# Half-row input matmuls of two chunks paired on the array's two halves, and the work ordered in groups of four chunks

## The chip, the cores and the metric

The kernel runs on one core of one Trainium2 chip. The metric is the device time of one execution in microseconds; the median of three runs of the kernel before is 2363.09 us (2362.44 to 2365.78). The profile shows one execution, whose span from the first to the last instruction is 2360.8 us.

## The reference

The input is x with 4 x 4096 tokens of 192 features. A causal convolution of 7 taps, with a softmax over the taps of each of 8 heads, is followed by two feed-forward layers:

```
w = softmax(weight)                      # 8 heads, 7 taps
x = conv(x, w)                           # 16384 tokens x 192
h = x @ w_in_a                           # 192 x 2048
g = max(h, 0) ** 2
x = g @ w_out_a                          # 2048 x 192
h = x @ w_in_b
out = max(0.01 * h, h) @ w_out_b         # float32
```

## The kernel before, in words

Features stand on partitions and tokens on the free axis. The 16,384 tokens are cut into 32 tiles of 512. Layer A's product of a tile and layer B's product of a tile are each a *phase* of 16 *chunks* of 128 hidden features; phases of A and B alternate, 64 in all.

Every matmul takes operands rounded to a shorter format (fp32r), so that each float32 value is held as a rounded part (hi) and what the rounding left (lo), and a product is built of hi x hi, lo x hi and hi x lo. The 192 input features are 128 plus a *rest* of 64. The tile `in_rest` holds the rest's hi on partitions 0 to 63 and its lo on 64 to 127; `win_rest_hi` holds the rest rows of the weights' hi twice, so one matmul (L222) gives hi x hi and hi x lo together. `win_rest_lo` holds the weights' lo twice as well (L221): its first 64 rows give lo x hi, the product that is needed, and the other 64 give lo x lo.

TensorE (PE) issues for each chunk `up`, five matmuls into one of four PSUM banks `h_ps` (L218 to L222), and `down`, five matmuls from `g_hi` and `g_lo` into the sums `y_ps` and `y_rest_ps` (L236 to L241). `up` runs LAG = 3 chunks ahead of `down`, one chunk of each in turn; near the end of a phase it takes the first chunks of the next phase. ScalarE (ACT) copies `h_ps` to `act` (L290) and rounds `g` to `g_hi` (L298); VectorE (DVE) makes `g` (L452 in A, L454 in B) and `g_lo` (L459). Each of these queues is written out by hand, in program order, with semaphores. Into them are put, after given chunks of a phase, side steps: ACT's `leave_psum` (L324, L329: the finished sums of the phase before), its `split_hi` (L310, L313: the hi of the next input), DVE's convolution taps (L427, L431), `add_rest` (L469) and `split_lo` (L439, L442). POOL makes the lo parts of the weights at the start, quarter by quarter (L381 to L389). The sync queue loads weights and x and stores the output.

The waits that matter here: `up` waits for `act_ready` of the chunk four before (its PSUM bank is free), `down` for `g_hi_ready` and `g_lo_ready` of its chunk, the first `up` of a phase for the split input.

Of the kernel before, what the change touches and what calls it, by code (L numbers as in the profile page):

```python
# [29 lines left out]
P = 128  # L30
TILE = 512
LAG = 3
RING = LAG + 1
ACT_RING = 2
WARM_UP = 20
# [3 lines left out]
def build(nc, x, taps, w_in, w_out, out):  # L39
# [7 lines left out]
    QC = CHUNKS // QUARTERS  # L47
    assert width == TAPS - 1 + TILE and 2 * REST == P and CHUNKS % RING == 0 and tiles >= 4

    with ExitStack() as ctx:  # L50
# [42 lines left out]
        act = sb("act", [P, ACT_RING, TILE])  # L93
        g = sb("g", [P, RING, TILE])
        g_hi = sb("g_hi", [P, RING, TILE], F32R)
        g_lo = sb("g_lo", [P, RING, TILE], F32R)

# [64 lines left out]
        def _(sp):  # L162
# [4 lines left out]
            def load_quarter(q):  # L167
                s, m = q % 2, q // QUARTERS
                cols = slice(q % QUARTERS * QC * P, (q % QUARTERS + 1) * QC * P)
                if q >= 2:  # L170
                    sp.wait_ge(w_lo_ready, 4 * (q - 1))
# [33 lines left out]
        def _(pe):  # L205
            def up(m, c, n, tile, first=False, last=False):

                f = slice(c * P, (c + 1) * P)
                h = h_ps[c % RING][:, :]
                i, before = source(m, tile, last)  # L210
                if first and c % QC == 0:
                    pe.wait_ge(w_lo_ready, 4 * (c // QC) + 2)
                if c == 0:
                    pe.wait_ge(in_hi_ready[i], 2 * before + 2)
                    pe.wait_ge(in_lo_ready[i], 2 * before + 2)
                if c >= RING or not first_phase(n, c):
                    pe.wait_ge(act_ready, n - RING + 1)
                nc.tensor.matmul(h, win_lo[m][:, f], in_hi[i][:, :], start=True, stop=False)  # L218
                nc.tensor.matmul(h, win_hi[m][:, f], in_hi[i][:, :], start=False, stop=False)  # L219
                nc.tensor.matmul(h, win_hi[m][:, f], in_lo[i][:, :], start=False, stop=False)  # L220
                nc.tensor.matmul(h, win_rest_lo[m][:, f], in_rest[i][:, :], start=False, stop=False)  # L221
                nc.tensor.matmul(h, win_rest_hi[m][:, f], in_rest[i][:, :], start=False,  # L222
                                 stop=True).then_inc(h_ready, 1)

            def down(m, c, n, tile, first=False, last=False):

                w_hi, w_rest, w_lo = (wout[m][:, c, k * P:(k + 1) * P] for k in range(3))
                hi, lo = g_hi[:, c % RING, :], g_lo[:, c % RING, :]
                main, rest = sums(m, tile, last)
                begin, end = c == 0, c == CHUNKS - 1  # L230
                if first and c % QC == 0:
                    pe.wait_ge(w_lo_ready, 4 * (c // QC) + 4)
                if c == 0 and emptied(m, tile, last):
                    pe.wait_ge(*emptied(m, tile, last))
                pe.wait_ge(g_hi_ready, n + 1)
                nc.tensor.matmul(main, w_lo, hi, start=begin, stop=False)  # L236
                nc.tensor.matmul(rest, w_rest, hi, start=begin, stop=False)  # L237
                pe.wait_ge(g_lo_ready, n + 1)
                nc.tensor.matmul(rest, w_rest, lo, start=False, stop=end)  # L239
                nc.tensor.matmul(main, w_hi, lo, start=False, stop=False)  # L240
                nc.tensor.matmul(main, w_hi, hi, start=False, stop=end).then_inc(down_done, 1)  # L241

            def phase(m, n0, tile, then=None, first=False, last=False):


                for c in range(CHUNKS):
                    ahead = c + LAG
                    if ahead < CHUNKS:
                        up(m, ahead, n0 + ahead, tile, first, last)
                    elif then:  # L250
                        then(ahead - CHUNKS, n0 + ahead)
                    down(m, c, n0 + c, tile, first, last)


            pe.wait_ge(w_hi_ready, 1)
            for _ in range(WARM_UP):
                nc.tensor.matmul(y_ps[A][:, :], win_hi[A][:, 0:P], win_hi[A][:, 0:QC * P], start=True, stop=True)
            for c in range(LAG):
                up(A, c, c, 0, first=True)
            phase(A, 0, 0, lambda c, n: up(A, c, n, 1), first=True)  # L260
            phase(A, CHUNKS, 1, lambda c, n: (pe.wait_ge(w_lo_ready, 8 * QUARTERS),
                                              up(B, c, n, 0)))
            with pe.Fori(0, tiles - 2) as t:
                n0 = 2 * CHUNKS * t + 2 * CHUNKS
                phase(B, n0, t, lambda c, n: up(A, c, n, t + 2))
                phase(A, n0 + CHUNKS, t + 2, lambda c, n: up(B, c, n, t + 1))
            n0 = 2 * CHUNKS * (tiles - 1)
            phase(B, n0, tiles - 2, lambda c, n: up(B, c, n, tiles - 1, last=True))
            phase(B, n0 + CHUNKS, tiles - 1, last=True)
# [3 lines left out]
        def _(sc):  # L273
# [11 lines left out]
            def activate(m, c, n):  # L285

                sc.wait_ge(h_ready, n + 1)
                if c >= ACT_RING or not first_phase(n, c):
                    sc.wait_ge(g_ready, n - ACT_RING + 1)
                nc.scalar.activation(act[:, c % ACT_RING, :], h_ps[c % RING][:, :],  # L290
                                     ACT.Relu if m == A else ACT.Copy).then_inc(act_ready, 1)

            def round_hi(c, n):

                sc.wait_ge(g_ready, n + 1)
                if c >= RING or not first_phase(n, c):
                    sc.wait_ge(down_done, n - RING + 1)
                nc.scalar.activation(g_hi[:, c % RING, :], g[:, c % RING, :], ACT.Copy).then_inc(g_hi_ready, 1)  # L298

            def split_hi(m, tile, left=None, last=False):  # L300
# [72 lines left out]
        def _(gp):  # L373
            for q in range(2 * QUARTERS):
# [11 lines left out]
                gp.wait_ge(w_hi_ready, 3 * q + 3)  # L386
                nc.gpsimd.tensor_tensor(wout[m][:, chunks, 2 * P:2 * D], stage_out[s][:, :, 0:P],  # L387
                                        wout[m][:, chunks, 0:P].bitcast(F32), ALU.subtract).then_inc(w_lo_ready, 1)
# [5 lines left out]
        def _(ve):  # L394
# [39 lines left out]
            def split_lo(m, tile, last=False):  # L434

                main, rest = (conv, conv_rest) if m == A else (y[A], y_rest[A])
                i, before = source(m, tile, last)
                ve.wait_ge(in_hi_ready[i], 2 * before + 1)
                nc.vector.tensor_tensor(in_lo[i][:, :], main[:, :], in_hi[i][:, :].bitcast(F32),  # L439
                                        ALU.subtract).then_inc(in_lo_ready[i], 1)  # L440
                ve.wait_ge(in_hi_ready[i], 2 * before + 2)
                nc.vector.tensor_tensor(in_rest[i][REST:P, :], rest[:, :], in_rest[i][0:REST, :].bitcast(F32),  # L442
                                        ALU.subtract).then_inc(in_lo_ready[i], 1)

            def nonlinear(m, c, n):

                ve.wait_ge(act_ready, n + 1)
                if c >= RING or not first_phase(n, c):
                    ve.wait_ge(g_lo_ready, n - RING + 1)
                a, out_g = act[:, c % ACT_RING, :], g[:, c % RING, :]  # L450
                if m == A:
# [4 lines left out]
            def rounded_off(c, n):  # L456

                ve.wait_ge(g_hi_ready, n + 1)
                nc.vector.tensor_tensor(g_lo[:, c % RING, :], g[:, c % RING, :], g_hi[:, c % RING, :].bitcast(F32),  # L459
                                        ALU.subtract).then_inc(g_lo_ready, 1)  # L460
# [84 lines left out]
```

## Time and profile before

| what | value |
|---|---|
| median of 3 runs | 2363.09 us |
| profiled execution, span | 2360.8 us |
| PE busy | 2334.7 us, 99%, 10,260 matmuls |
| PE weight loads busy | 1928.3 us, 82% |
| DVE busy | 1741.3 us, 74% |
| ACT busy | 1297.4 us, 55% |
| TensorE clock granted, mean | 0.998 |
| DMA moved | 32.86 MB |

The page carries no separate time for the profiled execution beyond its span. PE is matmul and PEld the weight load that precedes each matmul and runs beside the one before. A matmul's own duration is longer than the distance to the next one, since matmuls are pipelined, so the distance between starts is what a matmul costs in a row of them.

### The profile page before, as it was taken

To read this page: it belongs to the slowest core of one execution; us is meant where nothing else is said; L and a number is where in the kernel's file an instruction comes from. 1 tells how busy PE (TensorE), PEld (TensorE's weight loads), DVE (VectorE), ACT (ScalarE), POOL (GpSimd) and SP (SyncE) were. 2 spreads that over 40 slices of the span, in tenths; PEclk is the share of its full clock that TensorE was granted. 3 is DMA by queue.
4 is the path that set the end of the run, shared out by engine and by line. 5 is a ranking of instruction groups with operands and counts; after the bars stand their busy time and mean duration, and the time that the engine had idled before them with its cause. 6 is when DMAs were issued, how large, how long until landed. Compare 5 with 4: busy or idle time off the path is not lost.

```text
span 2360.8 us, 33130 instructions
## 1 busy us (share of the span) xinstructions
PE 2334.7 (99%) x10260; PEld 1928.3 (82%) x10260; DVE 1741.3 (74%) x2697; ACT 1297.4 (55%) x2331; POOL 59.7 (3%) x36
## 2 busy tenths in 40 slices
PE   6999999999999999999999999999999999999999
PEld 4788888888888888888888888888888888888887
DVE  8777777677777777777777767777777777777765
ACT  5555555555555555555555555555555555555554
POOL 7200000000000000000000000000000000000000
PEclk9999999999999999999999999999999999999999
DMA  3100000000000000000000000000000000000000
GB/s 107 39 14 13 0 13 13 13 13 10 4 13 13 13 13 0 13 13 13 13 0 13 13 13 13 13 0 13 13 13 13 0 13 13 13 13 4 10 7 14
DMA packets 21152, 32.86 MB, mean 14 GB/s; under 512 B 2705, under 2 KB 6801, under 8 KB 21137
## 3 DMA queue, kind: packets, MB, share of 16 engines
q1 hardware_dynamic: 20992, 32.66, 4.7%
q8 instruction: 8, 0.13, 0.0%
q14 instruction: 8, 0.06, 0.0%
q10 hardware_dynamic: 144, 0.01, 0.0%
HBM read 20.08 MB, written 12.58 MB: 14 GB/s over the span
## 4 chain that ended last, share of the span: by engine, by line
PE 96%; DVE 1%; issue 1%; ACT 0%; DMA 0%; POOL 0%; SPq 0%; ACTq 0%
PE y_rest_ps L239 10%; PE y_ps L241 10%; PE y_ps L240 10%; PE y_ps L236 10%; PE y_rest_ps L237 10%; PE h_ps L222 10%; PE h_ps L221 10%; PE h_ps L220 10%; PE h_ps L219 10%; PE h_ps L218 10%; DVE g_lo L459 0%; DMA stage_out<-w_out_a 0%; DVE g L452 0%; DVE conv_rest L431 0%; POOL win_lo L381 0%
## 5 line engine op out<-in xcount | busy, mean ns | idle before, releaser
L290 ACT ACTIVATE act<-h_ps 128x512 f32<-128x512 f32 x1024 | 612.3, 598 | 1022.9 <-PE h_ps L222 1015.9
L459 DVE TENSOR_TENSOR g_lo<-g,g_hi 128x512 fp32r<-128x512 f32 x1024 | 706.5, 690 | 0.1
L452 DVE TENSOR_TENSOR g<-act 128x512 f32<-128x512 f32 x512 | 362.8, 709 | 425.9 <-ACT act L290 424.9
L298 ACT ACTIVATE g_hi<-g 128x512 fp32r<-128x512 f32 x1024 | 638.0, 623 | 18.0 <-DVE g L452 17.8
L454 DVE SCALAR_TENSOR_TENSOR g<-act 128x512 f32<-128x512 f32 x512 | 353.1, 690 | 182.7 <-ACT act L290 179.9
L239 PE MATMUL y_rest_ps<-g_lo,wout 128*128 128x512 f32 x1024 | 399.8, 390 | 9.7 <-DVE g_lo L459 9.7
L218 PE MATMUL h_ps<-in_hi,win_lo 128*128 128x512 f32 x1024 | 399.0, 390 | 1.0 <-DVE in_rest L442 1.0
L236 PE MATMUL y_ps<-g_hi,wout 128*128 128x512 f32 x1024 | 398.7, 389 | 0.8 <-ACT g_hi L298 0.8
L241 PE MATMUL y_ps<-g_hi,wout 128*128 128x512 f32 x1024 | 398.9, 390 | 0.0
L221 PE MATMUL h_ps<-in_rest,win_rest_lo 128*128 128x512 f32 x1024 | 398.9, 390 | 0.0
L220 PE MATMUL h_ps<-in_lo,win_hi 128*128 128x512 f32 x1024 | 398.8, 390 | 0.0
L219 PE MATMUL h_ps<-in_hi,win_hi 128*128 128x512 f32 x1024 | 398.8, 389 | 0.0
L240 PE MATMUL y_ps<-g_lo,wout 128*128 128x512 f32 x1024 | 398.7, 389 | 0.0
L222 PE MATMUL h_ps<-in_rest,win_rest_hi 128*128 128x512 f32 x1024 | 398.7, 389 | 0.0
L237 PE MATMUL y_rest_ps<-g_hi,wout 128*128 128x512 f32 x1024 | 398.6, 389 | 0.0
L239 PEld LDWEIGHTS y_rest_ps<-g_lo,wout 128*128 128x128 f32 x1024 | 192.4, 188 | 53.8 <-DVE g_lo L459 14.2
L218 PEld LDWEIGHTS h_ps<-in_hi,win_lo 128*128 128x128 f32 x1024 | 192.5, 188 | 41.4 <-POOL wout L387 1.4
L236 PEld LDWEIGHTS y_ps<-g_hi,wout 128*128 128x128 f32 x1024 | 192.4, 188 | 41.2 <-ACT g_hi L298 1.2
L220 PEld LDWEIGHTS h_ps<-in_lo,win_hi 128*128 128x128 f32 x1024 | 192.5, 188 | 40.2
L222 PEld LDWEIGHTS h_ps<-in_rest,win_rest_hi 128*128 128x128 f32 x1024 | 192.5, 188 | 40.1
L221 PEld LDWEIGHTS h_ps<-in_rest,win_rest_lo 128*128 128x128 f32 x1024 | 192.4, 188 | 40.0
L237 PEld LDWEIGHTS y_rest_ps<-g_hi,wout 128*128 128x128 f32 x1024 | 192.4, 188 | 40.0
(41 smaller groups left out, 1276.5 us busy)
## 6 DMA issues: line engine op xcount, KB each, us to landing
x_raw<-x_tiles SPq DMA_DIRECT2D x32, 259.0 KB, 2.9
out_tiles<-y SPq DMA_DIRECT2D x32, 256.0 KB, 2.0
x_raw_rest<-x_tiles SPq DMA_DIRECT2D x32, 129.5 KB, 2.9
out_tiles<-y_rest SPq DMA_DIRECT2D x32, 128.0 KB, 2.3
stage_out<-w_out_a SPq DMA_DIRECT2D x4, 384.0 KB, 5.0
stage_out<-w_out_b SPq DMA_DIRECT2D x4, 384.0 KB, 4.2
stage_in<-w_in_a SPq DMA_DIRECT2D x4, 256.0 KB, 3.5
stage_rest<-w_in_a SPq DMA_DIRECT2D x8, 128.0 KB, 3.8
```

The source lines that it names most:

```text
L218: nc.tensor.matmul(h, win_lo[m][:, f], in_hi[i][:, :], start=True, stop=False)
L219: nc.tensor.matmul(h, win_hi[m][:, f], in_hi[i][:, :], start=False, stop=False)
L220: nc.tensor.matmul(h, win_hi[m][:, f], in_lo[i][:, :], start=False, stop=False)
L221: nc.tensor.matmul(h, win_rest_lo[m][:, f], in_rest[i][:, :], start=False, stop=False)
L222: nc.tensor.matmul(h, win_rest_hi[m][:, f], in_rest[i][:, :], start=False, stop=True).then_inc(h_ready, 1)
L236: nc.tensor.matmul(main, w_lo, hi, start=begin, stop=False)
L237: nc.tensor.matmul(rest, w_rest, hi, start=begin, stop=False)
L239: nc.tensor.matmul(rest, w_rest, lo, start=False, stop=end)
L240: nc.tensor.matmul(main, w_hi, lo, start=False, stop=False)
L241: nc.tensor.matmul(main, w_hi, hi, start=False, stop=end).then_inc(down_done, 1)
L298: nc.scalar.activation(g_hi[:, c % RING, :], g[:, c % RING, :], ACT.Copy).then_inc(g_hi_ready, 1)
L459: nc.vector.tensor_tensor(g_lo[:, c % RING, :], g[:, c % RING, :], g_hi[:, c % RING, :].bitcast(F32), ALU.subtract).then_inc(g_lo_ready, 1)
```

## The change

The 64 rows of `win_rest_lo` that are needed are now kept once: for an even chunk of a pair on partitions 0 to 63, for the odd one on 64 to 127. A new tile `in_low` holds the rest's hi on partitions 64 to 127. For every group of four chunks a new function `rest_pairs` issues four matmuls of 64 rows each (L220 and L222 of the new kernel), alternately on the lower and the upper half of the array's rows, into the four `h_ps` banks; the product lo x lo is no longer made. `up` then has four matmuls of 128 rows. PE's order is now: `ups` of a whole group, then `down` of the four chunks of the group before. `rest_pairs` waits for all four banks of the group before at once. `act` has 4 slots instead of 2, `g_hi` and `g_lo` 8 instead of 4. ACT makes `in_low` with one more copy in each `split_hi`; POOL makes `win_rest_lo` in two operations of 64 rows x 256 instead of one of 128 x 512.

```diff
-LAG = 3
-RING = LAG + 1
-ACT_RING = 2
+GROUP = 4
+RING = GROUP
+G_RING = 2 * GROUP
...
-        win_rest_lo = [sb(f"win_rest_lo{m}", [P, F], F32R) for m in (A, B)]
+        win_rest_lo = [sb(f"win_rest_lo{m}", [P, CHUNKS // 2, P], F32R) for m in (A, B)]
...
+            def rest_pairs(m, k, n, tile, first=False, last=False):
+                i, before = source(m, tile, last)
+                if first:
+                    pe.wait_ge(w_lo_ready, 5 * k + 3)
+                if k == 0:
+                    pe.wait_ge(in_hi_ready[i], 3 * before + 3)
+                    pe.wait_ge(in_lo_ready[i], 2 * before + 2)
+                if not first_phase(n, 0):
+                    pe.wait_ge(act_ready, n)
+                for j in range(0, GROUP, 2):
+                    pair = (k * GROUP + j) // 2
+                    nc.tensor.matmul(h_ps[j][:, :], win_rest_lo[m][0:REST, pair, :], in_rest[i][0:REST, :],
+                                     start=True, stop=False)
+                    nc.tensor.matmul(h_ps[j + 1][:, :], win_rest_lo[m][REST:P, pair, :], in_low[i][REST:P, :],
+                                     start=True, stop=False)
...
-                nc.tensor.matmul(h, win_lo[m][:, f], in_hi[i][:, :], start=True, stop=False)
+                nc.tensor.matmul(h, win_lo[m][:, f], in_hi[i][:, :], start=False, stop=False)
                 nc.tensor.matmul(h, win_hi[m][:, f], in_hi[i][:, :], start=False, stop=False)
                 nc.tensor.matmul(h, win_hi[m][:, f], in_lo[i][:, :], start=False, stop=False)
-                nc.tensor.matmul(h, win_rest_lo[m][:, f], in_rest[i][:, :], start=False, stop=False)
                 nc.tensor.matmul(h, win_rest_hi[m][:, f], in_rest[i][:, :], start=False,
                                  stop=True).then_inc(h_ready, 1)
+            def ups(m, k, n, tile, first=False, last=False):
+                rest_pairs(m, k, n, tile, first, last)
+                for c in range(k * GROUP, (k + 1) * GROUP):
+                    up(m, c, tile, last)
...
-                for c in range(CHUNKS):
-                    ahead = c + LAG
-                    if ahead < CHUNKS:
-                        up(m, ahead, n0 + ahead, tile, first, last)
+                for k in range(GROUPS):
+                    ahead = n0 + (k + 1) * GROUP
+                    if k + 1 < GROUPS:
+                        ups(m, k + 1, ahead, tile, first, last)
                     elif then:
-                        then(ahead - CHUNKS, n0 + ahead)
-                    down(m, c, n0 + c, tile, first, last)
+                        then(ahead)
+                    for c in range(k * GROUP, (k + 1) * GROUP):
+                        down(m, c, n0 + c, tile, first, last)
...
                 nc.scalar.activation(in_rest[i][0:REST, :], rest[:, :], ACT.Copy).then_inc(in_hi_ready[i], 1)
+                nc.scalar.activation(in_low[i][REST:P, :], rest[:, :], ACT.Copy).then_inc(in_hi_ready[i], 1)
...
-                nc.gpsimd.tensor_tensor(win_rest_lo[m][:, cols], stage_rest[s][:, :],
-                                        win_rest_hi[m][:, cols].bitcast(F32), ALU.subtract).then_inc(w_lo_ready, 1)
+                for odd, rows in enumerate((slice(0, REST), slice(REST, P))):
+                    gp.wait_ge(w_lo_ready, 5 * q + 1 + odd)
+                    nc.gpsimd.tensor_tensor(win_rest_lo[m][rows, pairs, :], rest[rows, :, odd, :],
+                                            rest_hi[rows, :, odd, :], ALU.subtract).then_inc(w_lo_ready, 1)
```

In the loop over tiles, PE's queue before has `up` and `down` of single chunks in turn (`h_ps` is written by `up`, `y_ps` and `y_rest_ps` by `down`):

```order
L218 MATMUL h_ps<-in_hi,win_lo 128x512 [waits act_ready]
L219 MATMUL h_ps<-in_hi,win_hi 128x512
L220 MATMUL h_ps<-in_lo,win_hi 128x512
L221 MATMUL h_ps<-in_rest,win_rest_lo 128x512
L222 MATMUL h_ps<-in_rest,win_rest_hi 128x512
L235 REGISTER_ALU
L236 MATMUL y_ps<-g_hi,wout 128x512 [waits g_hi_ready]
L237 MATMUL y_rest_ps<-g_hi,wout 128x512
L239 MATMUL y_rest_ps<-g_lo,wout 128x512 [waits g_lo_ready]
L240 MATMUL y_ps<-g_lo,wout 128x512
L241 MATMUL y_ps<-g_hi,wout 128x512
```

The same queue after, from the last `down` of a group over the four half-row matmuls to the first chunk's `up`; the wait for the banks stands at the first of the four:

```order
L257 MATMUL y_ps<-g_lo,wout 128x512
L258 MATMUL y_ps<-g_hi,wout 128x512
L217 REGISTER_ALU
L220 MATMUL h_ps<-in_rest,win_rest_lo 128x512 [waits act_ready]
L222 MATMUL h_ps<-in_low,win_rest_lo 128x512
L220 MATMUL h_ps<-in_rest,win_rest_lo 128x512
L222 MATMUL h_ps<-in_low,win_rest_lo 128x512
L230 MATMUL h_ps<-in_hi,win_lo 128x512
L231 MATMUL h_ps<-in_hi,win_hi 128x512
L232 MATMUL h_ps<-in_lo,win_hi 128x512
L233 MATMUL h_ps<-in_rest,win_rest_hi 128x512
```

What was L221 of four chunks now stands ahead of the group, in front of all of its other matmuls; twelve more matmuls of `up` and then the twenty of the four `down` follow before the next four of half the rows.

On ACT, in phase B of the loop, the third copy of the input's split is the only instruction added; before it are the two that were there:

```order
L306 ACTIVATE act<-h_ps 128x512 [waits g_ready,h_ready]
L314 ACTIVATE g_hi<-g 128x512 [waits down_done,g_ready]
L323 ISA [waits h_ready]
L326 ACTIVATE in_hi<-conv 128x512 [waits conv_step0]
L329 ACTIVATE in_rest<-conv_rest 64x512 [waits conv_step1]
L330 ACTIVATE in_low<-conv_rest 64x512
```

`act<-h_ps` of the next chunk is queued behind the new copy.

## Rows read from the trace of the kernel before

**Rows 1.** The page's totals: busy us (share of the span) xinstructions.

```profile
span 2360.8 us, 33130 instructions
PE 2334.7 (99%) x10260; PEld 1928.3 (82%) x10260; DVE 1741.3 (74%) x2697; ACT 1297.4 (55%) x2331; POOL 59.7 (3%) x36
```

**Rows 2.** The page's chain that ended last, shares by engine.

```profile
PE 96%; DVE 1%; issue 1%; ACT 0%; DMA 0%; POOL 0%; SPq 0%; ACTq 0%
```

**Rows 3.** Groups by line: xcount | busy us, mean ns | idle before.

```profile
L239 PE MATMUL y_rest_ps<-g_lo,wout 128*128 128x512 f32 x1024 | 399.8, 390 | 9.7 <-DVE g_lo L459 9.7
L221 PE MATMUL h_ps<-in_rest,win_rest_lo 128*128 128x512 f32 x1024 | 398.9, 390 | 0.0
L221 PEld LDWEIGHTS h_ps<-in_rest,win_rest_lo 128*128 128x128 f32 x1024 | 192.4, 188 | 40.0
```

**Rows 4.** Time line of the loop: start us, us, engine, line, operation.

```profile
1001.87 0.39 PE L218 MATMUL h_ps<-in_hi,win_lo 128*128 128x512 f32 x1
1001.88 0.19 PEld L219 LDWEIGHTS h_ps<-in_hi,win_hi 128*128 128x128 f32 x1
1002.10 0.39 PE L219 MATMUL h_ps<-in_hi,win_hi 128*128 128x512 f32 x1
1002.33 0.39 PE L220 MATMUL h_ps<-in_lo,win_hi 128*128 128x512 f32 x1
1002.55 0.39 PE L221 MATMUL h_ps<-in_rest,win_rest_lo 128*128 128x512 f32 x1
1002.78 0.39 PE L222 MATMUL h_ps<-in_rest,win_rest_hi 128*128 128x512 f32 x1
```

**Rows 5.** Windows of the start and of the steady stretch, busy us (x).

```profile
core 0: us, PE busy (x) PEld busy (x) DVE busy (x) ACT busy (x) POOL busy (x), PEclk, DMA share, GB/s
18.00:66.00 48.00, 37.70 (x145) 27.62 (x146) 42.30 (x45) 25.23 (x45) 40.38 (x21) 0.96 0.35 98
200.00:2300.00 2100.00, 2100.00 (x9267) 1738.86 (x9266) 1548.85 (x2423) 1158.92 (x2085) 0.00 (x0) 1.00 0.04 11
```

**Rows 6.** Time line, PE and its weight load after a wait.

```profile
24.29 0.19 PEld L239 LDWEIGHTS y_rest_ps<-g_lo,wout 128*128 128x128 f32 x1 [1.54 <-DVE g_lo L459]
24.29 0.50 PE L239 MATMUL y_rest_ps<-g_lo,wout 128*128 128x512 f32 x1 [1.12 <-DVE g_lo L459]
24.63 0.40 PE L240 MATMUL y_ps<-g_lo,wout 128*128 128x512 f32 x1
```

**Rows 7.** Time line of ACT (leaving of PSUM, then the splits of an input).

```profile
983.95 0.59 ACT L324 COPY y_rest_lo<-y_rest_ps 64x512 f32<-64x512 f32 x1
984.56 0.59 ACT L329 COPY y<-y_ps 128x512 f32<-128x512 f32 x1
...
1003.21 0.60 ACT L290 ACTIVATE act<-h_ps 128x512 f32<-128x512 f32 x1 [1.15 <-PE h_ps L222]
1003.70 0.62 ACT L298 ACTIVATE g_hi<-g 128x512 fp32r<-128x512 f32 x1
1006.49 0.62 ACT L310 ACTIVATE in_hi<-conv 128x512 fp32r<-128x512 f32 x1
1007.01 0.62 ACT L313 ACTIVATE in_rest<-conv_rest 64x512 fp32r<-64x512 f32 x1
1007.74 0.60 ACT L290 ACTIVATE act<-h_ps 128x512 f32<-128x512 f32 x1
```

**Rows 8.** One B phase and one A phase of DVE, busy us (x).

```profile
976.81:1012.90 36.09, 36.09 (x161) 29.89 (x160) 31.09 (x49) 19.92 (x37) 0.00 (x0) 1.00 0.00 0
1012.90:1049.34 36.44, 36.44 (x163) 30.16 (x162) 22.59 (x36) 20.10 (x37) 0.00 (x0) 1.00 0.08 22
```

**Rows 9.** Time line of POOL at the start.

```profile
19.57 1.29 POOL L384 TENSOR_TENSOR win_rest_lo<-stage_rest,win_rest_hi 128x512 fp32r<-128x512 f32 x1
22.52 1.17 POOL L389 TENSOR_TENSOR wout<-stage_out,wout 128x256 fp32r<-128x256 f32 x1
```

More of the change, by code:

```diff
@@ L47, in build @@
     QC = CHUNKS // QUARTERS
-    assert width == TAPS - 1 + TILE and 2 * REST == P and CHUNKS % RING == 0 and tiles >= 4
+    GROUPS = CHUNKS // GROUP
+    assert width == TAPS - 1 + TILE and 2 * REST == P and CHUNKS % G_RING == 0 and tiles >= 4 and QC == GROUP
     with ExitStack() as ctx:
@@ L91, in build @@
         in_rest = [sb(f"in_rest{i}", [P, TILE], F32R) for i in range(2)]
-        act = sb("act", [P, ACT_RING, TILE])
+        in_low = [sb(f"in_low{i}", [P, TILE], F32R) for i in range(2)]
+        act = sb("act", [P, RING, TILE])
         g = sb("g", [P, RING, TILE])
-        g_hi = sb("g_hi", [P, RING, TILE], F32R)
-        g_lo = sb("g_lo", [P, RING, TILE], F32R)
+        g_hi = sb("g_hi", [P, G_RING, TILE], F32R)
+        g_lo = sb("g_lo", [P, G_RING, TILE], F32R)
         y = [sb(f"y{m}", [P, TILE]) for m in (A, B)]
@@ L208, in up @@
+            def up(m, c, tile, last=False):
                 f = slice(c * P, (c + 1) * P)
                 h = h_ps[c % RING][:, :]
[L210 to L217, printed above, removed]
@@ L218, in up @@
-                nc.tensor.matmul(h, win_lo[m][:, f], in_hi[i][:, :], start=True, stop=False)
+                i, _ = source(m, tile, last)
+                nc.tensor.matmul(h, win_lo[m][:, f], in_hi[i][:, :], start=False, stop=False)
                 nc.tensor.matmul(h, win_hi[m][:, f], in_hi[i][:, :], start=False, stop=False)
                 nc.tensor.matmul(h, win_hi[m][:, f], in_lo[i][:, :], start=False, stop=False)
-                nc.tensor.matmul(h, win_rest_lo[m][:, f], in_rest[i][:, :], start=False, stop=False)
@@ L222, in up @@
                 nc.tensor.matmul(h, win_rest_hi[m][:, f], in_rest[i][:, :], start=False,
                                  stop=True).then_inc(h_ready, 1)
+            def ups(m, k, n, tile, first=False, last=False):
+                rest_pairs(m, k, n, tile, first, last)
+                for c in range(k * GROUP, (k + 1) * GROUP):
+                    up(m, c, tile, last)
             def down(m, c, n, tile, first=False, last=False):
                 w_hi, w_rest, w_lo = (wout[m][:, c, k * P:(k + 1) * P] for k in range(3))
-                hi, lo = g_hi[:, c % RING, :], g_lo[:, c % RING, :]
+                hi, lo = g_hi[:, c % G_RING, :], g_lo[:, c % G_RING, :]
@@ L257, in _ @@
                 nc.tensor.matmul(y_ps[A][:, :], win_hi[A][:, 0:P], win_hi[A][:, 0:QC * P], start=True, stop=True)
[L258 to L262, printed above, removed]
+            ups(A, 0, 0, 0, first=True)
+            phase(A, 0, 0, lambda n: ups(A, 0, n, 1), first=True)
+            phase(A, CHUNKS, 1, lambda n: (pe.wait_ge(w_lo_ready, 10 * QUARTERS), ups(B, 0, n, 0)))
             with pe.Fori(0, tiles - 2) as t:
                 n0 = 2 * CHUNKS * t + 2 * CHUNKS
-                phase(B, n0, t, lambda c, n: up(A, c, n, t + 2))
-                phase(A, n0 + CHUNKS, t + 2, lambda c, n: up(B, c, n, t + 1))
+                phase(B, n0, t, lambda n: ups(A, 0, n, t + 2))
+                phase(A, n0 + CHUNKS, t + 2, lambda n: ups(B, 0, n, t + 1))
             n0 = 2 * CHUNKS * (tiles - 1)
-            phase(B, n0, tiles - 2, lambda c, n: up(B, c, n, tiles - 1, last=True))
+            phase(B, n0, tiles - 2, lambda n: ups(B, 0, n, tiles - 1, last=True))
             phase(B, n0 + CHUNKS, tiles - 1, last=True)
@@ L287, in activate @@
                 sc.wait_ge(h_ready, n + 1)
-                if c >= ACT_RING or not first_phase(n, c):
-                    sc.wait_ge(g_ready, n - ACT_RING + 1)
-                nc.scalar.activation(act[:, c % ACT_RING, :], h_ps[c % RING][:, :],
+                if c >= RING or not first_phase(n, c):
+                    sc.wait_ge(g_ready, n - RING + 1)
+                nc.scalar.activation(act[:, c % RING, :], h_ps[c % RING][:, :],
                                      ACT.Relu if m == A else ACT.Copy).then_inc(act_ready, 1)
@@ L295, in round_hi @@
                 sc.wait_ge(g_ready, n + 1)
-                if c >= RING or not first_phase(n, c):
-                    sc.wait_ge(down_done, n - RING + 1)
-                nc.scalar.activation(g_hi[:, c % RING, :], g[:, c % RING, :], ACT.Copy).then_inc(g_hi_ready, 1)
+                if c >= G_RING or not first_phase(n, c):
+                    sc.wait_ge(down_done, n - G_RING + 1)
+                nc.scalar.activation(g_hi[:, c % G_RING, :], g[:, c % RING, :], ACT.Copy).then_inc(g_hi_ready, 1)
             def split_hi(m, tile, left=None, last=False):
@@ L383, in _ @@
                 gp.wait_ge(w_hi_ready, 3 * q + 2)
-                nc.gpsimd.tensor_tensor(win_rest_lo[m][:, cols], stage_rest[s][:, :],
-                                        win_rest_hi[m][:, cols].bitcast(F32), ALU.subtract).then_inc(w_lo_ready, 1)
+                pairs = slice(qm * QC // 2, (qm + 1) * QC // 2)
+                rest = stage_rest[s][:, :].rearrange("r (c two p) -> r c two p", two=2, p=P)
+                rest_hi = win_rest_hi[m][:, cols].bitcast(F32).rearrange("r (c two p) -> r c two p", two=2, p=P)
+                for odd, rows in enumerate((slice(0, REST), slice(REST, P))):
+                    gp.wait_ge(w_lo_ready, 5 * q + 1 + odd)
+                    nc.gpsimd.tensor_tensor(win_rest_lo[m][rows, pairs, :], rest[rows, :, odd, :],
+                                            rest_hi[rows, :, odd, :], ALU.subtract).then_inc(w_lo_ready, 1)
                 gp.wait_ge(w_hi_ready, 3 * q + 3)
+                gp.wait_ge(w_lo_ready, 5 * q + 3)
                 nc.gpsimd.tensor_tensor(wout[m][:, chunks, 2 * P:2 * D], stage_out[s][:, :, 0:P],
@@ L449, in nonlinear @@
                     ve.wait_ge(g_lo_ready, n - RING + 1)
-                a, out_g = act[:, c % ACT_RING, :], g[:, c % RING, :]
+                a, out_g = act[:, c % RING, :], g[:, c % RING, :]
                 if m == A:
@@ L458, in rounded_off @@
                 ve.wait_ge(g_hi_ready, n + 1)
-                nc.vector.tensor_tensor(g_lo[:, c % RING, :], g[:, c % RING, :], g_hi[:, c % RING, :].bitcast(F32),
+                nc.vector.tensor_tensor(g_lo[:, c % G_RING, :], g[:, c % RING, :], g_hi[:, c % G_RING, :].bitcast(F32),
                                         ALU.subtract).then_inc(g_lo_ready, 1)
```

9 lines of the change are left out of this document (4 added, 5 removed).

## The prediction

> **What bounds the kernel now.** I read the page's totals first, then the chain of waits, the groups by line, and last the time line. PE is busy in 99% of the span and the other engines at most 74% [rows 1]; the chain that ended last runs over PE for 96% [rows 2]. Busy time alone would not prove a bound, since matmul records overlap, so the time line has to say what one costs: starts lie 0.22 to 0.23 us apart, in `up` and on into `down` [rows 4], while a record lasts 390 ns [rows 3]. From 200 to 2300 us there are 9267 matmuls in 2100.00 us with no gap [rows 5], which is 0.2266 us each. Each weight load lasts 0.19 us and starts with the matmul before its own, so it is hidden [rows 4]. Outside this stretch PE loses about 10.3 us between 18 and 66 us, where it waits for DVE and POOL (37.70 of 48.00 us busy [rows 5]). Whatever is taken from PE's row of matmuls thus comes off the time one for one, as long as ACT and DVE keep up.
>
> **What goes.** L221 stands once in each chunk, 1024 times [rows 3], and has no idle time before it. A group of four chunks loses 4 x 0.2266 = 0.906 us; over 256 groups 232 us.
>
> **What comes in its place.** Each group gets four matmuls of 64 rows and the full 512 columns, on alternating halves of the array's rows. No half-row matmul and no change between whole and half stands in the trace of before, so I bound the cost T of these four, measured as what they add between the last `down` and the first `up` matmul.
> - The four alone. If the two halves work side by side and everything is hidden, a pair costs one step: 2 x 0.2266 = 0.453 us. If they do not overlap at all, 4 x 0.2266 = 0.906 us. Between them lies a start that is offset: each half has its own weight load, and after a wait, where the load is not hidden, the next matmul starts 0.34 us behind (24.29 to 24.63) instead of 0.23 [rows 6], so an exposed load costs 0.11 us. The second half's load has to follow the first's, which moves the last matmul out by that much once: 0.453 + 0.11 = 0.56 us. I take this.
> - The two changes, into halves and back to the whole. At least nothing. At most the array has to be empty, which by the record is 0.39 us after the start instead of 0.2266 [rows 3, 4], and then the load is exposed: 0.39 + 0.11 - 0.2266 = 0.27 us each. I take 0.11 us each, the price that rows 6 show for a matmul whose load could not run ahead, as that is the nearest event of which the trace has a price; it assumes that emptying costs little beside it.
>
> So T = 0.56 + 2 x 0.11 = 0.78 us, with bounds 0.45 and 0.906 + 0.54 = 1.45 us. The group becomes 0.906 - 0.78 = 0.126 us shorter: 256 x 0.126 = 32 us.
>
> The exposed load of 0.11 us agrees with the Trainium skill, page "TensorE: Matmul & The Clock Gate", section "LDWEIGHTS (loading the stationary operand)": the time follows the columns, not the rows, 128 / 1.2 = 107 ns. By that rule a load of 64 rows is no cheaper than one of 128, which speaks against halving the term.
>
> **The new order, on PE.** `rest_pairs` waits until `act` of all four chunks of the group before is made. Behind it in PE's queue stand its group's `up` and the next twenty `down` matmuls. Between the last `up` of a group and this wait stand the twenty matmuls of four `down`: 20 x 0.2266 = 4.53 us. ACT starts on a chunk 0.43 us after its last matmul (1002.78 to 1003.21) and ends 0.60 us later [rows 4, 7]: 1.03 us, so the wait is met 3.5 us ahead. If `split_hi` stands before it, three copies at the 0.52 us from one start to the next (1006.49 to 1007.01 [rows 7]) take 1.56 us of that; a `g_hi` in front takes 0.5 more. About 1.4 to 1.9 us are left, so I cost this wait at nothing. If that cover were gone, the wait would cost 0.11 us for the exposed load and its own length in every group.
>
> `down` now needs its `g_lo` much later than it is made: after `ups` of the next group, over 4 us behind. The 8 slots of `g_hi` and `g_lo` allow this, and the 4 of `act` let ACT empty the banks without waiting for DVE.
>
> **ACT and DVE.** `leave_psum` stands behind chunk 3 of a phase, but the last `down` of the phase before now ends 4.53 us after that chunk's `up`, not ahead of it. ACT waits there, and so does DVE's `add_rest`, one copy of 0.59 us later [rows 7]. DVE reaches `add_rest` about 2 us after chunk 3 is ready and waits until 4.53 + 0.16 + 0.59 = 5.3 us, so some 3.3 us of new idle time per phase. DVE is busy 31.1 us in a B phase, 22.6 in an A phase [rows 8]. With 3.3 added these are 34.4 and 25.9 us, against 16 x 9 x 0.2266 + 4 x 0.78 = 35.7 us that PE then needs. It fits, narrowly in B. ACT has 20 us of work [rows 8], plus one copy of 0.52 and some 4 us of waiting. I cost all of it at nothing.
>
> **Start and end.** POOL makes `win_rest_lo` in two operations of 256 columns instead of one of 1.29 us; one of that width takes 1.17 us [rows 9]: 1.05 us more per quarter, 6 us in eight. Only the first six lie where PE waits. PE's first group does not need more than before, as `in_low` is made while DVE still works on `in_lo`. Since the start is set by DVE and POOL, the gain of its six groups is not had there: 6 x 0.126 = 0.8 us. For the longer POOL work I add nothing, with bounds -4 us (fewer stalls, since `down` comes later) and +5 us. The end is as before: the last sums leave PSUM after PE's last matmul.
>
> **Sum.** The profiled span: 2360.8 - 32.3 + 0.8 = 2329.3 us. The median lies 2.3 us above the span; with it 2331.6, so I say 2332 us (-1.3%).
>
> **Rivals.**
> 1. Changes between whole and half cost nothing and the loads are hidden. T is 0.45 to 0.56: 2363 - 256 x (0.35 to 0.45) = 2248 to 2274 us. For it: PE hides every load in rows 4, and four half matmuls in a row let the second pair's loads run under the first. Against it: nothing in the trace shows two matmuls at work in the array without a common step.
> 2. Slower: the array is emptied at each of the two changes and the load is exposed, so each costs 0.27 us; T = 0.56 + 0.54 = 1.10 us, 256 x 0.194 = 50 us longer, 2413 us. It happens 512 times, ahead of L220 and of L230 of the new kernel. It decides from a change of (0.906 - 0.56) / 2 = 0.173 us on: above that the kernel is slower than before. For it: the record's end at 0.39 us is when ACT may start on the result (0.43 in rows 4, 7), so the pipe behind a matmul is that long. Against it: only the array, not the way to PSUM and its semaphore, would need to be empty. The Trainium skill has this as a rule ("TensorEngine Tiling (Array Packing)", section "Key Properties": changing the tiling mode, not just the tile, drains TensorE); by it the time would be up to this rival's, and no row here shows it.
> 3. The halves do not work side by side, since their rows stand as single matmuls in one queue: T = 0.906 plus 0 to 0.22 us for the changes, 2363 to 2419 us. Against it: nothing in these rows but that the two use different rows and banks.
> 4. ACT or DVE falls behind in the groups. Each group would wait. If DVE's 3.3 us of new idle time came onto PE in the 32 B phases, it would be 106 us, 2438 us. Against it: the margins above.
>
> **How the numbers follow.** Forecast 0.42 (its own range, a change costing 0.05 to 0.16 us, 2300 to 2358 us), rival 1 0.22, rival 2 0.17, rival 3 0.13, rival 4 0.03; 0.03 is left for a start that goes otherwise. The range takes in the upper edge of rival 1 and rival 2: 2262 to 2415 us. What this kernel's measurement can tell from no change is 0.2%, or 4.7 us: T between 0.89 and 0.92. The upper edge of the forecast's case, the middle between it and rival 2, and the lower edge of rival 3 fall there: 0.07. Faster is the rest of the forecast (0.39), rival 1 and a little more: 0.63; slower 0.30.
>
> **What would show it.** In the changed kernel's time line, the distance from the last `down` matmul (L258) to the first `up` matmul (L230) less one step is T: 0.78 by the forecast, 0.45 to 0.56, 1.10, or 0.906 and more by the rivals. The starts of the four inside tell the rest: in pairs less than 0.15 us apart if the halves overlap, 0.2266 apart if not. The distances into the first and out of the last give the two changes. PE must show no wait for ACT or DVE after 100 us, and DVE a new idle time before `y_rest` of about 3 us per phase. The prediction is wrong if T is off, or if `h_ps`'s first matmul waits for `act` in the loop.

## The result and the profile after

The changed kernel takes 2359.47 us (median of 20 runs, 2358.35 to 2362.4) against 2363.76 us (20 runs of the kernel before beside it): a ratio of 0.9979, 95% interval 0.9973 to 0.9986. It is faster by 0.2%, where 1.3% was forecast. The time lies in the whole range that was stated (2262 to 2415 us) but 1.5 us above the forecast's own (2300 to 2358), and only about a seventh of the gain came.

The page of the changed kernel, totals and chain:

```profile
span 2356.5 us, 33210 instructions
PE 2329.3 (99%) x10260; PEld 1794.9 (76%) x10260; DVE 1689.5 (72%) x2697; ACT 1312.4 (56%) x2395; POOL 61.2 (3%) x44
...
PE 97%; DVE 1%; DMA 0%; issue 0%; ACT 0%; POOL 0%; SPq 0%; POOLq 0%; DVEq 0%; ACTq 0%
```

PE is still the bound: busy in 99% of the span, and 97% of the chain that ended last. The count of matmuls is the same too: four whole ones in a group became four half ones. What changed stands in the groups of the changed kernel (columns as in [rows 3]):

```profile
L230 PE MATMUL h_ps<-in_hi,win_lo 128*128 128x512 f32 x1024 | 428.5, 418 | 0.0
L231 PE MATMUL h_ps<-in_hi,win_hi 128*128 128x512 f32 x1024 | 402.1, 393 | 0.0
L230 PEld LDWEIGHTS h_ps<-in_hi,win_lo 128*128 128x128 f32 x1024 | 192.7, 188 | 125.5 <-issue 93.3
```

The matmul that follows the half ones (L230) is longer in the mean than the one behind it, and its weight load stood idle for 125 us in all, where a hidden load has about 40 us [rows 3]. The wait is put down to "issue": no semaphore held it. The time line of one group of the changed kernel, PE and two of the loads, shows why; the last `down` matmul of the group before is at 1006.95:

```profile
1006.95 0.39 PE L258 MATMUL y_ps<-g_hi,wout 128*128 128x512 f32 x1
1007.27 0.49 PE L220 MATMUL h_ps<-in_rest,win_rest_lo 64*128 64x512 f32 x1
1007.27 0.49 PE L222 MATMUL h_ps<-in_low,win_rest_lo 64*128 64x512 f32 x1
1007.61 0.39 PE L220 MATMUL h_ps<-in_rest,win_rest_lo 64*128 64x512 f32 x1
1007.61 0.39 PE L222 MATMUL h_ps<-in_low,win_rest_lo 64*128 64x512 f32 x1
1007.93 0.50 PE L230 MATMUL h_ps<-in_hi,win_lo 128*128 128x512 f32 x1
1008.27 0.39 PE L231 MATMUL h_ps<-in_hi,win_hi 128*128 128x512 f32 x1
1008.50 0.39 PE L232 MATMUL h_ps<-in_lo,win_hi 128*128 128x512 f32 x1
```

```profile
1007.27 0.18 PEld L220 LDWEIGHTS h_ps<-in_rest,win_rest_lo 64*128 64x128 f32 x1 [0.35 <-issue]
1007.27 0.18 PEld L222 LDWEIGHTS h_ps<-in_low,win_rest_lo 64*128 64x128 f32 x1
1007.93 0.19 PEld L230 LDWEIGHTS h_ps<-in_hi,win_lo 128*128 128x128 f32 x1 [0.36 <-issue]
```

Three things are to be seen. The two halves of a pair start in the same 10 ns, matmuls and loads alike: they work side by side, without an offset. Into the halves (1006.95 to 1007.27) and out of them (1007.61 to 1007.93) the distance is 0.32 us instead of 0.23, and at both places the load starts only with its matmul, not ahead of it. Behind such a matmul the next stands at 0.34 us, the exposed load of [rows 6]. In the window of the loop nothing waits for another engine:

```profile
core 0: us, PE busy (x) PEld busy (x) DVE busy (x) ACT busy (x) POOL busy (x), PEclk, DMA share, GB/s
200.00:2300.00 2100.00, 2100.00 (x9281) 1618.77 (x9280) 1503.09 (x2425) 1175.25 (x2149) 0.00 (x0) 1.00 0.04 11
```

So the loss is in the sequence of matmuls itself. Taken from the 128th to the 1004th chunk (the start of the last `down` matmul of each), four chunks take 9.067 us before ((2314.05 - 328.45) / 219) and 9.053 us after ((2310.63 - 327.95) / 219). The group became 0.013 us shorter instead of 0.126; 256 groups make 3.4 us, and the spans differ by 4.3 us. The rest is not the loop's. PE's last matmul starts 4.6 us earlier (2351.38 against 2355.98), so some 1.2 us were gained at the start, and 0.3 us were lost again behind that matmul. At the start the first `up` comes at 17.15 us instead of 17.91, but PE then waits for `act`, of which more below.

**The four matmuls' cost T, measured.** 9.053 - 36 x 0.2267 = 0.893 us. Averaged over 248 groups of the time line, the distances between starts are: last `down` to first pair 0.318, to the second pair 0.335, to L230 0.326, to L231 0.338, and then six steps of 0.228 to 0.236, mean 0.2315, before 0.2267 is reached again. Two pairs are two steps, 0.453. What remains is 0.44 us: two changes of 0.205 us (0.09 us by which the load starts late, 0.11 us of exposed load) and 0.03 us in the slower steps behind them.

### The profile page after: what moved, and what is told of

The parts are those of the page before. It is cut to its first block, busy times and chain, and to the rows that moved or that the text cites. A ratio compares the mean times of both kernels' runs of the same rounds, so it can differ in the third digit from the quotient of the medians.

```text
span 2356.5 us, 33210 instructions
## 1 busy us (share of the span) xinstructions
PE 2329.3 (99%) x10260; PEld 1794.9 (76%) x10260; DVE 1689.5 (72%) x2697; ACT 1312.4 (56%) x2395; POOL 61.2 (3%) x44
## 4 chain that ended last, share of the span: by engine, by line
PE 97%; DVE 1%; DMA 0%; issue 0%; ACT 0%; POOL 0%; SPq 0%; POOLq 0%; DVEq 0%; ACTq 0%
PE h_ps L230 12%; PE h_ps L231 10%; PE h_ps L233 10%; PE h_ps L232 10%; PE y_ps L253 10%; PE y_rest_ps L256 10%; PE y_ps L257 10%; PE y_rest_ps L254 10%; PE y_ps L258 10%; PE h_ps L220 7%; DMA stage_out<-w_out_a 0%; DVE g_lo L482 0%; DVE conv_rest L454 0%; DVE g L475 0%; POOL win_lo L398 0%
## 5 line engine op out<-in xcount | busy, mean ns | idle before, releaser
L306 ACT ACTIVATE act<-h_ps 128x512 f32<-128x512 f32 x1024 | 606.0, 592 | 695.6 <-PE h_ps L233 694.0
L314 ACT ACTIVATE g_hi<-g 128x512 fp32r<-128x512 f32 x1024 | 645.2, 630 | 175.4 <-DVE g L477 127.5
L230 PE MATMUL h_ps<-in_hi,win_lo 128*128 128x512 f32 x1024 | 428.5, 418 | 0.0
L231 PE MATMUL h_ps<-in_hi,win_hi 128*128 128x512 f32 x1024 | 402.1, 393 | 0.0
L230 PEld LDWEIGHTS h_ps<-in_hi,win_lo 128*128 128x128 f32 x1024 | 192.7, 188 | 125.5 <-issue 93.3
L258 PEld LDWEIGHTS y_ps<-g_hi,wout 128*128 128x128 f32 x1024 | 192.3, 188 | 39.9
L253 PEld LDWEIGHTS y_ps<-g_hi,wout 128*128 128x128 f32 x1024 | 192.3, 188 | 39.9
L257 PEld LDWEIGHTS y_ps<-g_lo,wout 128*128 128x128 f32 x1024 | 192.3, 188 | 39.9
```

The lines of the kernel that those rows point to most:

```text
L230: nc.tensor.matmul(h, win_lo[m][:, f], in_hi[i][:, :], start=False, stop=False)
L306: nc.scalar.activation(act[:, c % RING, :], h_ps[c % RING][:, :], ACT.Relu if m == A else ACT.Copy).then_inc(act_ready, 1)
L314: nc.scalar.activation(g_hi[:, c % G_RING, :], g[:, c % RING, :], ACT.Copy).then_inc(g_hi_ready, 1)
```

## The experiments

My theory after the result: halves run side by side at one step a pair, each change between whole and half rows costs 0.20 us and some, and the order in groups costs nothing in the loop. The rivals: the new order loses what the halves win; a pair costs more than a step; the loss belongs to the wait for four banks at the head of a group.

### The order alone

```diff
-                for j in range(0, GROUP, 2):
-                    pair = (k * GROUP + j) // 2
-                    nc.tensor.matmul(h_ps[j][:, :], win_rest_lo[m][0:REST, pair, :], in_rest[i][0:REST, :], ...)
-                    nc.tensor.matmul(h_ps[j + 1][:, :], win_rest_lo[m][REST:P, pair, :], in_low[i][REST:P, :], ...)
+                for j in range(GROUP):
+                    nc.tensor.matmul(h_ps[j][:, :], win_rest_lo[m][:, (k * GROUP + j) // 2, :], in_rest[i][:, :], ...)
```

> The changed kernel, with its four half-row matmuls of a group replaced by four of all 128 rows at the same place (they take the even chunk's weight rows and the odd one's together, so the sums are others; everything else, the order in groups, the rings, the third copy on ScalarE and POOL's two operations, stays). It takes away only the halves. Theory 1 (the order in groups costs nothing in the loop, all of the change is in the four matmuls and the two changes between whole and half): steps of 0.227 us through the whole group, group period 40 x 0.2266 = 9.064 us, 2363 us less 0 to 2 us from the start. Rival (the new order itself loses time that the halves win back): a period above 9.07 us, 2370 us or more.

Measured: ratio 0.9995 (0.9986 to 1.0004), 2363.0 us. In its time line four matmuls of 128 rows stand at the head of the group, on the step:

```profile
1008.53 0.39 PE L255 MATMUL y_ps<-g_hi,wout 128*128 128x512 f32 x1
1008.76 1.07 PE L219 MATMUL h_ps<-in_rest,win_rest_lo 128*128 128x512 f32 x4
1009.67 0.39 PE L227 MATMUL h_ps<-in_hi,win_lo 128*128 128x512 f32 x1
```

From 1008.76 to 1009.67 is 0.91 us, four steps, and the period of four chunks is 9.067 us, that of the kernel before. The order in groups costs nothing in the loop, and the wait for four banks, which is here too, costs nothing there either. All of the 0.013 us of a group are the halves'.

### All four on one half

```diff
-                    nc.tensor.matmul(h_ps[j + 1][:, :], win_rest_lo[m][REST:P, pair, :], in_low[i][REST:P, :], ...)
+                    nc.tensor.matmul(h_ps[j + 1][:, :], win_rest_lo[m][0:REST, pair, :], in_rest[i][0:REST, :], ...)
```

> The changed kernel, with all four half-row matmuls of a group on the lower 64 rows (the odd chunks take the even chunks' weights, so their sums are others). Theory 1 (two halves run side by side because they sit on different rows): now they go one after another, 0.227 us apart, so a group gets 2 x 0.2266 = 0.453 us longer, 256 x 0.453 = 116 us, 2475 us. Rival (half-row matmuls are simply issued in pairs or are cheaper than whole ones, whichever rows they use): no change, 2359 us.

Measured: ratio 1.0498 (1.0482 to 1.0514), 2482.0 us. The time line of this kernel:

```profile
1001.93 0.39 PE L258 MATMUL y_ps<-g_hi,wout 128*128 128x512 f32 x1
1002.25 0.49 PE L220 MATMUL h_ps<-in_rest,win_rest_lo 64*128 64x512 f32 x1
1002.58 0.39 PE L222 MATMUL h_ps<-in_rest,win_rest_lo 64*128 64x512 f32 x1
1002.82 0.39 PE L220 MATMUL h_ps<-in_rest,win_rest_lo 64*128 64x512 f32 x1
1003.05 0.39 PE L222 MATMUL h_ps<-in_rest,win_rest_lo 64*128 64x512 f32 x1
1003.38 0.50 PE L230 MATMUL h_ps<-in_hi,win_lo 128*128 128x512 f32 x1
```

They now stand one after another, a step apart: it is the different rows that let two matmuls overlap. The period is 9.533 us, 0.480 us above the changed kernel's. Two steps are 0.453; the 0.027 us over them are the 7 us by which the time lies above the 2475 us expected. The way in (0.32) and out (0.33) is what it was, so the price belongs to the change from 128 to 64 rows and back, not to the use of the upper half.

### Two runs of two

```diff
-                rest_pairs(m, k, n, tile, first, last)
-                for c in range(k * GROUP, (k + 1) * GROUP):
-                    up(m, c, tile, last)
+                for j in (0, 2):
+                    rest_pairs(m, k, n, tile, first, last, (j,))      # waits only at j == 0
+                    for c in (k * GROUP + j, k * GROUP + j + 1):
+                        up(m, c, tile, last)
```

> The changed kernel, with the same four half-row matmuls of a group, but in two runs of two: the first pair ahead of chunks 0 and 1, the second ahead of chunks 2 and 3. Four changes between whole and half per group instead of two. Theory 1 (each change costs 0.20 us for the emptying and the exposed load, plus some 0.015 us of slower steps after it): 256 x 0.44 = 113 us more, 2472 us. Rival (the loss sits in what stands once per group, the wait for the banks or the start of the group): 2359 us, less than 10 us away.

Measured: ratio 1.0427 (1.0411 to 1.0443), 2465.2 us. The time line around the second run of a group, which has no wait in front of it:

```profile
1006.73 0.39 PE L233 MATMUL h_ps<-in_rest,win_rest_hi 128*128 128x512 f32 x1
1007.04 0.50 PE L220 MATMUL h_ps<-in_rest,win_rest_lo 64*128 64x512 f32 x1
1007.05 0.50 PE L222 MATMUL h_ps<-in_low,win_rest_lo 64*128 64x512 f32 x1
1007.48 0.50 PE L230 MATMUL h_ps<-in_hi,win_lo 128*128 128x512 f32 x1
1007.81 0.39 PE L231 MATMUL h_ps<-in_hi,win_hi 128*128 128x512 f32 x1
```

The period is 9.473 us: two more changes cost 0.420 us, 0.21 each with the slower steps behind them. I had expected 0.44, and the time is 7 us below the 2472 us that follow from it. The rival that puts the loss on the head of the group falls, since this run stands in the middle of one. With a pair in two changes, 0.227 + 0.42 us, the pair is dearer than the two whole matmuls it stands for (0.453). A run of four breaks even almost exactly: 0.893 against 0.907.

### The pairs twice

```diff
-                for j in range(0, GROUP, 2):
+                for r, j in enumerate((0, 2, 0, 2)):                  # start=r < 2
```

> The changed kernel, with each of the four half-row matmuls of a group issued twice in one run of eight (the product is counted twice). Theory 1 (inside a run a pair costs one step of 0.227 us, and the rest of the 0.89 us is the two changes): two more steps per group, 0.453 us, 256 x 0.453 = 116 us, 2475 us. Rival (pairs cost more than a step, as the second half's weights are loaded behind the first's: 0.34 us a pair; the changes cost correspondingly less): 256 x 0.68 = 174 us, 2533 us.

Measured: ratio 1.0497 (1.0481 to 1.0513), 2481.6 us. The time line of the run of eight:

```profile
1001.67 0.49 PE L220 MATMUL h_ps<-in_rest,win_rest_lo 64*128 64x512 f32 x1
1001.68 0.49 PE L222 MATMUL h_ps<-in_low,win_rest_lo 64*128 64x512 f32 x1
1002.01 0.39 PE L220 MATMUL h_ps<-in_rest,win_rest_lo 64*128 64x512 f32 x1
1002.01 0.39 PE L222 MATMUL h_ps<-in_low,win_rest_lo 64*128 64x512 f32 x1
1002.24 0.39 PE L220 MATMUL h_ps<-in_rest,win_rest_lo 64*128 64x512 f32 x1
1002.25 0.39 PE L222 MATMUL h_ps<-in_low,win_rest_lo 64*128 64x512 f32 x1
1002.48 0.39 PE L220 MATMUL h_ps<-in_rest,win_rest_lo 64*128 64x512 f32 x1
1002.48 0.39 PE L222 MATMUL h_ps<-in_low,win_rest_lo 64*128 64x512 f32 x1
1002.80 0.50 PE L230 MATMUL h_ps<-in_hi,win_lo 128*128 128x512 f32 x1
```

Inside the run a pair costs 0.23 us (1002.01 to 1002.24 to 1002.48), so only the first pair carries an exposed load. That is the theory; at the rival's price the time would be 2533 us. The period is 9.537 us, 0.483 above the changed kernel's where two steps are 0.453. Of the 0.03 us more, here as in the experiment on one half, about 0.015 stand inside the run, where the two steps behind the exposed load take 0.235 and 0.233 us in the mean, and most of the rest in the steps behind the run, which stay above 0.2267 us for longer than in the changed kernel. What makes these steps longer is open.

### Every matmul on halves

If the two changes are all that eats the gain, a kernel without changes should have it. A matmul over 128 rows can be issued as two over 64, one on each half. The two halves are given different PSUM banks in every step; no run has them share one. In units of two chunks (E even, O odd, M and R the main and the rest sum of the two chunks four before) the half matmuls fill 19 steps on either half. The code is shortened, and its comments are added here:

```diff
+                low = "OOOOMMMMMMRRRREEEEE"      # the bank that rows 0 to 63 write in each step
+                high = "EEEERRRROOOOMMMMMMO"     # and rows 64 to 127
+                for k in range(19):
+                    ...                          # g_hi of the pair is waited for at 4, g_lo at 6
+                    if k == 8: turn("O")         # wait on PE's own last matmul of the bank's other half
+                    if k == 10: turn("R")
+                    if k == 12: turn("M")
+                    if k == 14: turn("E")
+                    mm(low[k], 0, ...)
+                    mm(high[k], 1, ...)
```

ACT's and DVE's queues are rewritten with it: two copies out of PSUM and two roundings in turn, the side steps behind a pair.

> A kernel made for this question: every matmul with 128 rows is now issued as two of 64 rows, one on each half of the array, so that between the warm-up and the end there is no change between whole and half. Work goes in units of two chunks: 19 steps, in each of which the lower and the upper half write different PSUM banks (the lower 4 for the odd chunk, 6 for the main sum, 4 for the rest of the sum, 5 for the even chunk; the upper in another order), against 20 whole steps before. A bank passes from one half to the other only after a semaphore wait on PE's own last matmul there, three or more steps later. ScalarE and VectorE work pair by pair (two copies, two roundings). Theory 1 (the gain of 0.5 step a chunk was lost to the two changes of 0.22 us per group and nothing else): 1024 x 0.5 x 0.2266 = 116 us come off, some 2250 us (2240 to 2265). Rival A (PE's queue cannot issue two loads and two matmuls in 0.227 us over long stretches; the runs of four or eight before had been queued during a wait): steps of 0.25 us or more, 2363 x 0.95 x 0.25 / 0.2266 = 2475 us. Rival B (the waits between the halves or for VectorE stop PE): gaps in the time line at the turns of a bank or ahead of g_lo, 2280 to 2400 us.

Measured: ratio 0.9531 (0.9516 to 0.9546), 2254.7 us. The page, a window and the time line of this kernel:

```profile
span 2253.3 us, 52208 instructions
PE 2223.1 (99%) x19476; PEld 1834.1 (81%) x19476; DVE 1743.7 (77%) x2697; ACT 1389.0 (62%) x2395; POOL 49.8 (2%) x44
```

```profile
200.00:2200.00 2000.00, 2000.00 (x17650) 1652.93 (x17648) 1552.63 (x2430) 1247.45 (x2151) 0.00 (x0) 1.00 0.04 11
```

```profile
1001.07 0.39 PE L276 MATMUL h_ps<-in_lo,win_hi 64*128 64x512 f32 x1
1001.07 0.39 PE L276 MATMUL y_ps<-g_lo,wout 64*128 64x512 f32 x1
1001.30 0.39 PE L276 MATMUL h_ps<-in_rest,win_rest_hi 64*128 64x512 f32 x2
```

17,650 half matmuls in 2000 us are 8825 steps of 0.2266 us: the step of the whole ones, with twice the instructions and no gap. PE keeps the pace (rival A falls), and the waits at the turns and for DVE cost nothing there (rival B falls in the loop; at the start PE still waits). The gain of 0.5 step a chunk is 1024 x 0.5 x 0.2266 = 116 us; 0.0469 x 2366.16 = 111 us were measured. What is missing lies outside the loop, at the start above all: the first `up` begins at 20.6 us instead of 17.9. This kernel is faster than both others. It shows that pairing costs nothing where there is no change, and with the experiments before it, that the changes took the gain of the changed kernel. It also changes ACT's and DVE's order, but PE had no wait for them in the loop in either kernel, so the time is not theirs.

### ACT's order at the start

```diff
-            phase(A, 0, {1: lambda: split_weights_hi(2), 4: lambda: split_weights_hi(3),
-                         7: lambda: split_weights_hi(4), 10: lambda: split_weights_hi(5),
-                         12: lambda: split_hi(A, 1)})
+            phase(A, 0, {3: lambda: split_weights_hi(2), 7: lambda: split_weights_hi(3),
+                         12: lambda: split_hi(A, 1), 13: lambda: split_weights_hi(4),
+                         15: lambda: split_weights_hi(5)})
```

> The changed kernel, with ScalarE's splits of the weights in the first phase put after chunks 3, 7, 13 and 15 instead of 1, 4, 7 and 10, so that the four copies out of PSUM of a group are not queued behind a split that waits for a DMA. Theory 1 (PE's first wait of 6.3 us for act in the changed kernel is ScalarE waiting for the weights' DMA with two copies queued behind it; the new wait for four banks at once is what exposed it): PE's waits before 66 us fall from about 19 us by 4 us or more, 2355 us. Rival (the start is set by VectorE and GpSimd, and the waits only move): 2359 us within 2 us.

In the changed kernel PE stands still after its first group, and ACT's time line shows what it waits for. The kernel with the order alone has this wait too (last line), so it comes with the groups and not with the halves:

```profile
28.07 0.76 PE L220 MATMUL h_ps<-in_rest,win_rest_lo 64*128 64x512 f32 x1 [6.34 <-ACT act L306]
...
24.56 0.63 ACT L296 ACTIVATE win_hi<-stage_in 128x512 fp32r<-128x512 f32 x1 [3.30 <-DMA stage_out<-w_out_a]
...
25.62 0.82 ACT L298 ACTIVATE wout<-stage_out 128x768 fp32r<-128x768 f32 x1
26.35 0.57 ACT L306 ACTIVATE act<-h_ps 128x512 f32<-128x512 f32 x1
...
27.86 2.04 PE L219 MATMUL h_ps<-in_rest,win_rest_lo 128*128 128x512 f32 x4 [6.11 <-ACT act L303]
```

Measured with the splits moved: ratio 0.9969 (0.9957 to 0.9981), 2357.8 us. The first wait is gone, but another came:

```profile
23.32 0.46 PE L220 MATMUL h_ps<-in_rest,win_rest_lo 64*128 64x512 f32 x1 [1.36 <-ACT act L306]
...
51.63 0.79 PE L220 MATMUL h_ps<-in_rest,win_rest_lo 64*128 64x512 f32 x1 [8.91 <-POOL win_rest_lo L406]
...
36.48 12.83 POOL L398 TENSOR_TENSOR win_lo<-stage_in,win_hi 128x512 fp32r<-128x512 f32 x1 [3.60 <-ACT win_hi L296]
```

The 16th `down` begins its last matmul at 71.43 us instead of 74.46, the 32nd at 108.75 instead of 110.67, and the span is 1.9 us shorter (2354.6 against 2356.5). The 6.3 us wait has the cause that I named: with the splits behind the copies, 1.36 us are left of it. But the gain did not come. Before 66 us PE stands idle for 21.5 us instead of 22.5, where a fall of 4 us or more was expected, and 2357.8 us lies in the rival's range (2357 to 2361), not at 2355: the waits moved. The weights of a later quarter are now late, since POOL's operation for them starts at 36.48 us, behind the moved split, and takes 12.83 us, where the ones before and behind it take 1.3 to 1.7. The changed kernel has such an operation as well (12.87 us from 41.43 us on), but on the next quarter, for which PE does not wait. DVE is busy without a gap through both; whether that holds POOL up was not tested. As the intervals of the two ratios overlap, the timing alone does not decide whether any gain is left.

## Why the prediction was wrong, point by point

- **PE is the bound, the step is 0.2266 us, and what L221 costs is 0.906 us a group:** right. The order alone has the period of before to 0.001 us.
- **The four alone, 0.56 us:** too dear. They cost 0.453, the lower bound of the text. I gave the second half's weight load 0.11 us behind the first's; in the rows both loads start together. The Trainium skill ("TensorEngine Tiling (Array Packing)", section "Key Properties") says that different tiles can execute loads and matmuls in parallel; by that rule this term was 0.453, and the trace agrees: the starts of a pair lie 3 ns apart in the mean.
- **Each of the two changes, 0.11 us:** this is the step that failed. It took the exposed load for the whole price and let the emptying of the array cost nothing beside it. Measured are 0.09 us of delay in front of the 0.11 us of load, 0.205 us together, twice, and 0.03 us in the steps behind: 0.44 instead of 0.22. The load starts 0.318 us after the last matmul's start, later than a step (0.227) but not as late as that matmul's record ends (0.39), so the upper bound of 0.27 was not reached. That the delay is the emptying is my reading; the runs show its length, and that it comes only where whole and half rows meet. The Trainium skill ("TensorEngine Tiling (Array Packing)", section "Key Properties") has it as a rule that changing the tiling mode drains TensorE; these 0.318 us agree with it.
- **The sum:** -0.11 and +0.22 us a group make T 0.893 instead of 0.78, and 256 x 0.113 = 29 us of the forecast 32 us are gone. The point at which rival 2 decides was put at 0.173 us a change, with an offset of 0.11 in the sum; without it it is 0.227 - 0.015 = 0.21. The measured 0.205 lies just on the good side, which is why the kernel is faster at all. That the sign came out as forecast is luck: two errors worked against each other. With the changes as measured and the four alone at my 0.56 us, T would have been 1.00 us and the kernel 24 us slower than before. The measured T stands in the band of 0.89 to 0.92 us that I had called hard to tell from no change.
- **ACT and DVE are covered:** right; PE has no wait for them from 100 us on. The new idle time of DVE before `y_rest` is smaller than my 3.3 us a phase, and ACT's before its copy somewhat over 2:

```profile
ACT y_rest_lo L341 <- PE y_ps L258: 152.6, 64, 6.2
DVE y_rest L492 <- ACT y_rest_lo L341: 93.7, 64, 6.1
```

  93.7 us in 64 waits are 1.5 us each (columns: us in total, times, the longest). I had let DVE arrive at `add_rest` 2 us after chunk 3 in every phase. In the loop the wait is 2.4 us in an A phase and 0.3 us in a B phase, where the convolution taps stand ahead of it.
- **The start:** I lost 0.8 us there and bounded it by -4 and +5; some 1.2 us gained there are inside, but by a path that I did not see. PE began 0.8 us earlier, stood 6.3 us for ACT, whose split of weights waited for a DMA with two copies behind it, and had made up for it by 66 us: the two waits that follow are 5.5 us together, where the kernel before waits 10.3 us. I named what is queued behind `rest_pairs` on PE, but for the start not what stands ahead of it on ACT. Nor did I price the clock. Between 18 and 66 us the granted clock is 0.89, where it was 0.96 [rows 5]. After PE had stood still for the 6.3 us, nine matmuls run at 0.50 (1.2 GHz), with steps of 0.43 us (same columns as in the windows above):

```profile
18.00:66.00 48.00, 36.12 (x145) 27.17 (x145) 40.57 (x45) 25.71 (x46) 41.48 (x27) 0.89 0.34 96
28.07:31.49 3.42, 3.42 (x9) 2.32 (x10) 3.42 (x3) 0.70 (x2) 3.14 (x3) 0.50 0.40 109
```

Rivals 3 and 4 are refuted, by the starts of a pair and by the windows. Rival 1 was right in that the pairs are free of offset, but not in that the changes cost nothing. Rival 2 had the kind of the loss right and its size too large: 0.27 us a change where 0.205 was measured, on top of the offset that is not there.

## What to carry to other kernels

For matmuls of 512 columns at the full clock, as here, a half-row matmul paired with one on the other half of the array costs half a step, but a change between whole and half rows costs nearly a whole step (0.205 us against 0.227), so a run of four between whole matmuls wins next to nothing, and a run of two loses. Where PE is the bound and a kernel has a product over 64 rows, it is worth trying to put all matmuls on halves, in an order in which the halves write different banks; here this brought 111 of the 116 us. When a price is unknown and its bounds lie on both sides of break-even, work out first at which value the sign changes; here a measurement of one change would have said more than the whole sum.

## What the runs showed that I had not expected

Two loads and two matmuls in each 0.2266 us, over 2000 us without a gap (17,650 half matmuls): PE's issue was not a limit at twice the instructions. And after a load that could not run ahead, four to nine steps are some 0.005 us longer than 0.2267 each (six in the changed kernel, nine at the start of the one before); in the experiments on one half and with the pairs twice this adds 0.03 us more to a group. Its cause is open.
